# Value products of a head pair in two groups instead of spread over its step

### What is the reference?

```python
scores = scale * np.matmul(q, k.transpose(0, 1, 3, 2))      # causal mask
a = np.exp(scores - scores.max(-1, keepdims=True))
a /= a.sum(-1, keepdims=True) + 1e-09
local = np.matmul(a, v)
q_p = phi(q)                                  # x > 0 ? x + 1 : exp(x)
mem_out = (q_p @ M_prev) / (q_p . z_prev + 1e-6)
x = g * mem_out + (1 - g) * local             # g = sigmoid(beta), per head
x = piecewise(x @ w_in) @ w_out               # 512 -> 2048 -> 512
out = leaky(x @ w2_in, alpha) @ w2_out        # 512 -> 2048 -> 512
```

### What does the change do?

The value products of the first half (j = 0 and 1) move behind the turns and scores 0 to 2 of the next pair, to stand together with j = 2. The value products of the second half (j = 0 to 3) move behind scores 6 of the next pair, together with j = 4. The waits on the copies of turned groups are placed anew for that order. No other engine's program is changed.

```diff
--- before.py
+++ after.py
@@ -678,21 +678,21 @@
                     scores(p, 8)
                     pe.wait_ge(s_prT_sb, NG * p + 1)
                     turn_prob(p, 2, par)
-                    pe.wait_ge(s_prT_sb, NG * p + 2)
+                    if not last:
+                        turn_k(p + 1)
+                        pe.wait_ge(s_prT_sb, NG * p + 2)
+                        turn_tails(p + 1, 1 - par, 1 - par)
+                        pe.wait_ge(s_prT_sb, NG * p + 3)
+                        turn_phi(p + 1, par)
+                        scores(p + 1, 0, 1, 2)
+                    pe.wait_ge(s_prT_sb, NG * p + 3)
                     values(par, 0, 0)
-                    if not last:
-                        turn_k(p + 1)
-                    pe.wait_ge(s_prT_sb, NG * p + 3)
                     values(par, 0, 1)
+                    values(par, 0, 2).then_inc(s_av, 1)
                     if last:
-                        values(par, 0, 2).then_inc(s_av, 1)
                         pe.wait_ge(s_exp, QT * PAIRS)
                         hidden(pe, 0, 0, 0, True)
                     else:
-                        turn_tails(p + 1, 1 - par, 1 - par)
-                        turn_phi(p + 1, par)
-                        scores(p + 1, 0, 1, 2)
-                        values(par, 0, 2).then_inc(s_av, 1)
                         pe.wait_ge(s_tails, 2 * p + 4)
                     turn_prob(p, 3, 1 - par)
                     if not last:
@@ -703,22 +703,18 @@
                     else:
                         scores(p + 1, 3)
                     pe.wait_ge(s_prT_sb, NG * p + 4)
-                    values(par, 1, 0)
                     turn_prob(p, 5, 1 - par)
                     if not last:
                         scores(p + 1, 4)
                     pe.wait_ge(s_prT_sb, NG * p + 5)
-                    values(par, 1, 1)
                     turn_prob(p, 6, par)
                     if not last:
                         scores(p + 1, 5)
-                    pe.wait_ge(s_prT_sb, NG * p + 6)
-                    values(par, 1, 2)
-                    if not last:
                         scores(p + 1, 6)
-                    values(par, 1, 3)
                     pe.wait_ge(s_prT_sb, NG * p + 7)
                     pe.sem_inc(s_pe_step)
+                    for j in range(4):
+                        values(par, 1, j)
                     values(par, 1, 4).then_inc(s_av, 1)
 
                 turn_q(0, 0)
```

More of the change, by code:

```diff
@@ L680, in pair @@
                     turn_prob(p, 2, par)
-                    pe.wait_ge(s_prT_sb, NG * p + 2)
-                    values(par, 0, 0)
                     if not last:
                         turn_k(p + 1)
+                        pe.wait_ge(s_prT_sb, NG * p + 2)
[3 more added lines that the diff above has]
+                        scores(p + 1, 0, 1, 2)
                     pe.wait_ge(s_prT_sb, NG * p + 3)
+                    values(par, 0, 0)
                     values(par, 0, 1)
+                    values(par, 0, 2).then_inc(s_av, 1)
                     if last:
-                        values(par, 0, 2).then_inc(s_av, 1)
                         pe.wait_ge(s_exp, QT * PAIRS)
```

### Where does the old version spend its time?

One profiled execution on the slowest core, in us unless ns is written; L12 is line 12 of the kernel. 1 busy time (PEld: TensorE's weight loads), 2 busy tenths in 40 slices (PEclk: granted clock), 3 DMA queues, 4 the chain that ended last, 5 costly groups with the idle time before them and its releaser, 6 DMA issues.

```text
span 1079.4 us, 16242 instructions
## 1 busy us (share of the span) xinstructions
PE 1060.6 (98%) x5434; PEld 823.8 (76%) x5434; DVE 504.5 (47%) x977; ACT 376.0 (35%) x820; POOL 295.5 (27%) x230
## 2 busy tenths in 40 slices
PE   8999999999999999999999999999999999999998
PEld 4655565555788888888888899888888888888897
DVE  7788888887442322332332247752322322232332
ACT  5776676767422422332232233101211211211121
POOL 4243434431122222132222222322222122122222
PEclk9999999999999999999999999999999999999999
DMA  4343333331120000000000002310100100000010
GB/s 92 70 100 87 91 98 90 80 90 21 39 79 1 1 1 1 0 0 0 0 0 0 0 26 93 99 59 0 39 1 1 39 0 0 0 39 0 0 40 20
DMA packets 88613, 37.75 MB, mean 35 GB/s; under 512 B 63744, under 2 KB 82176, under 8 KB 88576
## 3 DMA queue, kind: packets, MB, share of 16 engines
q1 hardware_dynamic: 88576, 37.25, 12.7%
HBM read 32.52 MB, written 4.72 MB: 34 GB/s over the span
## 4 chain that ended last, share of the span: by engine, by line
PE 90%; DVE 4%; ACT 3%; issue 2%; SPq 0%; DMA 0%; ACTq 0%; DVEq 0%; POOL 0%
PE y L877 37%; PE hid L823 37%; PE score L626 5%; PE turn L639 4%; PE acc L658 3%; ACT prob L312 2%; DVE total_eps L480 2%; PE acc L648 1%; PE score L586 1%; DVE prob L491 1%; PE turn L586 1%; ACT prT L323 1%; PE turn L604 0%; DMA z_in<-in_z_prev 0%; DVE total_inv L485 0%
## 5 line engine op out<-in xcount | busy, mean ns | idle before, releaser
L952 POOL TENSOR_TENSOR g_lo<-g_raw,g_hi 128x512 fp32r<-128x512 f32 (+1 forms) x160 | 192.4, 1203 | 623.9 <-ACT g_hi L935 623.9
L935 ACT ACTIVATE g_hi<-g_raw 128x512 fp32r<-128x512 f32 (+1 forms) x160 | 94.3, 589 | 399.3 <-PE y L877 351.0
L823 PE MATMUL hid<-x_hi,w_hi 128*128 128x512 f32 (+1 forms) x480 | 177.6, 370 | 0.0
L823 PE MATMUL hid<-x_hi,w_lo 128*128 128x512 f32 (+1 forms) x480 | 177.2, 369 | 0.0
L823 PE MATMUL hid<-x_lo,w_hi 128*128 128x512 f32 (+1 forms) x480 | 176.7, 368 | 0.0
L988 DVE TENSOR_SCALAR part<-hid,alpha_in 128x512 f32<-128x512 f32 (+1 forms) x80 | 55.8, 697 | 246.2 <-PE hid L823 246.2
L982 DVE TENSOR_SCALAR part<-hid 128x512 f32<-128x512 f32 (+1 forms) x80 | 51.0, 637 | 188.8 <-PE hid L823 188.2
L929 ACT ACTIVATE part<-part,half_col 128x512 f32<-128x512 f32 (+1 forms) x80 | 54.6, 683 | 160.0 <-DVE part L982 159.7
L823 PEld LDWEIGHTS hid<-x_hi,w_hi 128*128 128x128 f32 x480 | 90.4, 188 | 16.2 <-ACT prob L312 0.2
L823 PEld LDWEIGHTS hid<-x_lo,w_hi 128*128 128x128 f32 x480 | 90.4, 188 | 16.1
L823 PEld LDWEIGHTS hid<-x_hi,w_lo 128*128 128x128 f32 x480 | 90.4, 188 | 15.8
(11 more groups left out here) (100 smaller groups left out, 1696.4 us busy)
## 6 DMA issues: line engine op xcount, KB each, us to landing
w_stage<-in_moe_w_in SPq DMA_DIRECT2D x20, 256.0 KB, 2.6
w_stage<-in_moe_w_out SPq DMA_DIRECT2D x20, 256.0 KB, 3.0
q_in<-in_q SPq DMA_DIRECT2D x32, 128.0 KB, 2.4
k_in<-in_k SPq DMA_DIRECT2D x32, 128.0 KB, 2.3
v_in<-in_v SPq DMA_DIRECT2D x32, 128.0 KB, 2.4
out<-w_stage SPq DMA_DIRECT2D x4, 1024.0 KB, 4.2
w_raw<-in_moe_w_in SPq DMA_DIRECT2D x12, 256.0 KB, 2.7
w_raw<-in_moe_w_out SPq DMA_DIRECT2D x12, 256.0 KB, 2.8
```

Source lines behind the costliest of these rows:

```text
L823: mm = pe.matmul(hid[:, f % RING, 0:size(b)], wgt[:, at], x[:, c, 0:size(b)], start=c == 0 and wgt is hi and x is x_hi, stop=c == KC - 1 a ...
L935: act.activation(g_hi[:, f % G_RING, 0:t], g_raw[:, f % 2, 0:t], ACT.Copy)\
L952: pool.tensor_tensor(g_lo[:, f % G_RING, 0:t], g_raw[:, f % 2, 0:t], g_hi[:, f % G_RING, 0:t].bitcast(F32), ALU.subtract)\
```

### How long did it take before?

| | |
|---|---|
| time, median of 3 runs | 1081.14 us (1080.82 to 1081.42) |
| profiled execution, its own time | 1081.21 us |
| its span | 1079.4 us |
| PE (matmul) busy | 1060.6 us, 98% |
| PEld (weight load) busy | 823.8 us, 76% |
| DVE busy | 504.5 us, 47% |
| ACT busy | 376.0 us, 35% |
| POOL busy | 295.5 us, 27% |
| stretch 228 to 252 us: PE, DVE, ACT, POOL busy | 22.17, 20.97, 15.46, 10.88 us |
| granted TensorE clock in that stretch | 1.00 |

### Did it help?

New time over old: 1.0087, so slower.

The changed kernel takes 1090.62 us (median of 4 runs, 1090.41 to 1090.76), against 1081.21 us for the kernel before on the same chip (1080.82 to 1081.42): a ratio of 1.0087, with a 95% interval of 1.0070 to 1.0105. It is 9.4 us slower.

What follows compares the result with a forecast made beforehand. The prediction took a loop through several engines, not TensorE alone, as the bound. It added 15 x 1.1 = 16.5 us, less a little in pairs without weights to round, for 1096 us, between 1086 and 1102.

Steps and rivals of the forecast that it cites:

- the mechanism that the prediction named: Moved first-half products delay scores 3, then VectorE's rounding, GpSimd's w_lo, total_eps, scaling and the next first turn: 1.1 to 1.2 us.
- the earlier scores: On TensorE, scores 0 to 2 come at most 0.4 us earlier, held by ScalarE's copy of kT; VectorE is busy, so no gain.
- The late products fit into the idle time: Second-half value products, moved to the end, fit within TensorE's idle time that opens before the next pair's first turn.
- The mis-sized term: Delay of scores 3 per pair: 0.87 + 0.65 = 1.5 us of moved products, less 0.4 us, giving 1.1 to 1.2 us.
- The mis-sized count: 15 head pairs run the changed code, each charged 1.1 us: 16.5 us, less a little in pairs without weights to round.
- The other side: Delay absorbed before the scaling, denser scores 3 to 6 take the idle 0.87 us: about 1071 us; faster by over 0.2%, 0.11.

### Why was the prediction right, and where its size was off?

**Slower, as forecast.** The forecast was 1096 us, in a range of 1086 to 1102; measured were 1090.62 us against 1081.21. The main cause: the first-half value products now stand in front of the turns that precede scores 3 on TensorE. VectorE's rounding of the weights (w_hi) stands in program order behind the row extreme of scores 3, GpSimd's w_lo behind w_hi, and VectorE's total_eps ends only when w_lo does. So w_lo starts 0.72 us later in each step, and the step takes 17.49 us instead of 16.77. With the rounding w_hi alone moved forward, before VectorE makes phi, the changed order takes 1069.88 us and the old order 1070.13 us: the loss is gone once this link is cut. This is the mechanism that the prediction named, and its two errors below are of size.

**No gain from the earlier scores.** The prediction said that scores 0 to 2 would come 0.4 us earlier at most and that this buys nothing. They come 0.45 us earlier in the step (7.33 us after the first turn instead of 7.78). ScalarE's copy of kT holds them there, as the prediction said, and VectorE's first row extreme begins only 0.05 us earlier in the step (8.73 us against 8.78). All that it does is to take off a part of the delay behind them.

**The late products fit into the idle time.** With the second-half products moved alone the kernel took 1079.91 us against 1080.98, and its step was 16.77 us, unchanged, while TensorE's wait at the first turn grew from 0.87 to 1.59 us. With the first-half products moved alone it took 1091.70 us. The prediction had not foreseen the small gain of the second half, 1.1 us.

**The mis-sized term: 1.1 to 1.2 us per step, measured 0.72.** The prediction put the two moved products between scores 0 to 2 and turn 3 at 0.87 + 0.65 = 1.5 us, their durations when each stands alone. From the start of scores 0 to the start of turn 3 the kernel before took 175.75 - 174.43 = 1.32 us and the changed one 180.50 - 178.00 = 2.50 us, so they added 1.18 us; less 0.45 us, that is 0.73. Of the 1.18 us, 0.10 lie in the scores in front (0.95 us from start to start before, 1.05 after), the rest in the products. In one group the first-half products take 1.52 us, where apart they took 0.87 + 0.65 + 0.44 = 1.96 us. The duration of a short group by itself thus holds a part that the next product overlaps when it follows at once, and that part is not occupied time of TensorE. Scores 3, the rounding and w_lo all come 0.72 to 0.73 us later in the step.

**The mis-sized count: 15 steps.** The delay through w_lo acts only in the 12 steps that split weights, in which total_eps is long. Over the 11 periods from the first to the last long total_eps the kernel before took 246.96 - 61.76 = 185.20 us and the changed one 254.62 - 61.41 = 193.21 us: 8.0 us of the 9.4, or 0.73 a period. Up to there, in the early steps without weights, the changed kernel was even 0.35 us ahead (61.41 against 61.76). The prediction took off only "a little" for such steps. Behind the last long total_eps come some 1.7 us more. The step up to the first turn of the last pair adds 0.69 us (275.06 - 254.62 = 20.44 us against 266.71 - 246.96 = 19.75). The last step, up to the first feed-forward product, adds 0.64 us (281.75 - 275.06 = 6.69 us against 272.76 - 266.71 = 6.05): there the grouped first-half products wait 0.69 us for ScalarE's copy. The last 0.3 us were not taken apart. Both terms of the sum, the 1.1 us and the 15 steps, were too large, so no error hid another; with 12 steps of 0.72 us the same sum gives 8.6 us.

**The other side.** The strongest way to a gain was said to be that the delay is absorbed before the scaling and that the denser order takes the idle time, for 1071 us. The denser order did save TensorE 12.7 us of busy time over the kernel, but the whole 0.72 us reached the end of the step, and the saved time became waiting. Once w_hi stood earlier, the changed kernel took 1069.88 us; but so did the old order, within 0.25 us, and the gain is that of w_hi.

**Not the cause.** ScalarE's copy to xT now waits up to 1.5 us for the moved products, with exponentials behind it. With two exponentials put ahead of it the time stayed where it was, at 1090.61 us. It is a limit one layer below: with w_lo cut to 64 columns, the same move brought the changed order from 1074.09 to 1069.98 us.

### What carries over to other kernels?

When work moves on a busy engine, follow what stands behind it on the other engines in program order, also instructions that have no data in common with it: here a weight rounding behind a reduction decided the time. Take the occupied time of short products from the distance between their starts in a packed group and not from their durations alone, and count only those repetitions in which the link exists. A better order on one engine is worth nothing while another engine's end is what it waits for; with that end brought forward first, both orders here became 1% faster than the kernel before.

### What did the runs show of the hardware?

A VectorE instruction on 4 elements a partition can take 1.41 us. total_eps takes 0.17 us where GpSimd is idle (as at 30.16 us in the kernel before) and 1.33 to 1.41 us where it overlaps w_lo in the kernel before; started 0.33 us behind w_lo, it took 2.05 us; with w_lo cut short it took 0.80 us and ended within 0.03 us of GpSimd's next instruction. The 128x64 scaling took 1218 ns on average where GpSimd's product with z overlapped it and 314 ns where it did not. GpSimd is slowed too: with w_hi forward, w_lo begins while VectorE makes phi, and takes 2.74 us instead of 2.36. Not all of VectorE is held: in the kernel before, the inversion of two sums ran in 0.16 us inside GpSimd's scaling of phi by the norm, as these rows of its timeline show:

```profile
171.28 0.76 DVE L469 TENSOR_REDUCE low<-score 128x1 f32<-128x576 f32 x1
171.30 1.26 POOL L269 TENSOR_TENSOR phi<-phi,norm_gate 128x640 f32<-128x640 f32 x1 [5.63 <-DVE norm_gate L461]
...
171.96 0.16 DVE L485 RECIPROCAL total_inv<-total_eps 128x2 f32<-128x2 f32 x1
```

The Trainium skill's page "SBUF — State Buffer", section "🔬 SBUF: two separate sides", describes a port pair that VectorE and GpSimd share as an exclusive lock, which some kinds of VectorE instruction need and the loser of which blocks for the whole instruction of the other. The ends that coincide to 0.03 us, on an instruction of 4 elements, agree with a block and not with shared bandwidth.

TensorE's granted clock was 1.00 from 84 to 250 us in the kernel before and in the changed one, so the clock has no part in the difference.
